# Eight attention units instead of ten ahead of the first theta tile, and two units placed between mix blocks

### What does this kernel compute?

```python
attn = softmax(where(mask, q @ k.T / sqrt(D), -1e9)) @ v       # B=4, H=8, S=576, D=64
# heads 0-3: 0 <= q-k < 32;  heads 4-7: 0 <= q-k < 128 and (q-k) % 4 == 0
x = attn.transpose(0, 2, 1, 3).reshape(B, S, 512)
theta = x @ w_theta
y = w_tok_r @ (x * cos(theta)) + w_tok_i @ (x * sin(theta))    # over the tokens of a batch
u = x + y
o = u + relu(u @ w_ch)
h = relu(o @ w_in);  a, v = h[..., :512], h[..., 512:]
out = (a * (w_spatial @ normalise(v) + b_spatial[:, None])) @ w_out
```

### Which lines change?

`EARLY` goes from 10 to 8: units 0 to 7 are scored ahead of batch 0's first theta tile, and units 8 and 9 move behind the front, between mix blocks. The `keep_warm` items behind units 5 to 8 go; in their place stand 4 between the drains of units 8 and 9 and 13 ahead of the first tile (28 in all, where there were 32). The loads of the `tok` weights are re-spaced, and only one chunk, not four, is split ahead of the tile. The loads of queries and keys for units 8 to 10 are put off until behind the front's first part. From there to the end of batch 1 every unit runs later in the list than it did; by the end of batch 1's mix the list has caught up.

```diff
-        EARLY = 10
+        EARLY = 8
...
-            if i in (EARLY, EARLY + 3):
+            if i in (EARLY, EARLY + 3, EARLY + 6):
                 return TURNED
...
-        order += step(3) + [("load_w", 2)] + step(4) + [("load_w", 3), ("load_w", 4)] + weigh("theta", 0, ahead=0)
-        order += step(5) + [("load_w", 5)] + weigh("theta", 1, ahead=0) + [("keep_warm", 2)] + step(6) + [("load_w", 6)] + weigh("theta", 2, ahead=0)
-        order += [("keep_warm", 2)] + step(7) + [("load_w", 7)] + weigh("theta", 3, ahead=0) + [("keep_warm", 2)] + step(8) + [("load_w", 8)] + weigh("tok", 0, ahead=0)
-        order += [("keep_warm", 2)] + step(9) + [("load_w", 9), ("x", 0, 0), ("keep_warm", 2)] + flow("turn", 8) + [("keep_warm", 5)] + flow("norm", 10) + [("load_w", 10)] + weigh("tok", 1, ahead=0)
-        order += [("load_w", 11), ("x", 0, 1), ("x", 0, 2)] + weigh("tok", 2, 3)
-        order += [("table",), ("keep_warm", 6), ("tile", 0, 0)] + weigh("tok", 4)
-        order += [("tile", 0, 1)] + flow("value", 7) + [("rotate", 0, 0), ("split", 0, 0)] + weigh("tok", 5)
-        order += [("tile", 0, 2)] + drain(11) + [("rotate", 0, 1), ("split", 0, 1)] + weigh("tok", 6)
-        order += [("tile", 0, 3), ("rotate", 0, 2), ("split", 0, 2), ("front", 0)] + weigh("tok", 7)
+        order += step(3) + [("load_w", 2)] + step(4) + [("load_w", 3)] + weigh("theta", 0, ahead=0)
+        order += step(5) + weigh("theta", 1, ahead=0) + step(6) + [("load_w", 4)] + weigh("theta", 2, ahead=0)
+        order += step(7) + [("load_w", 5)] + weigh("theta", 3, ahead=0) + drain(8) + [("load_w", 6), ("keep_warm", 4)] + drain(9)
+        order += [("load_w", 7), ("x", 0, 0), ("x", 0, 1), ("x", 0, 2), ("load_w", 8), ("load_w", 9), ("keep_warm", 13)] + weigh("tok", 0, ahead=0)
+        order += [("load_w", 10), ("table",), ("tile", 0, 0)] + weigh("tok", 1, ahead=0) + [("load_w", 11)] + weigh("tok", 2)
+        order += [("tile", 0, 1)] + flow("value", 7) + [("rotate", 0, 0), ("split", 0, 0)] + weigh("tok", 3, 4)
+        order += [("tile", 0, 2)] + drain(10) + [("rotate", 0, 1), ("split", 0, 1)] + weigh("tok", 5)
+        order += [("tile", 0, 3), ("rotate", 0, 2), ("split", 0, 2), ("front", 0)] + weigh("tok", 6, 7)
+        later = [("load_qk", EARLY + k) for k in range(SLOTS)]
+        order = [item for item in order if item not in later] + later
...
             if b == 0:
-                order += step(at) + [("mix", b, 2)] + step(at + 1) + [("mix", b, 3)] + step(at + 2) + step(at + 3) + [("mix", b, 4)]
-                order += flow("turn", at + 2) + flow("value", at + 1) + score_and_drain(at + 4) + flow("value", at + 2) + xs_of
-                order += [("exp", at + 4), ("mix", b, 5)] + step(at + 5)
+                order += step(at - 2) + [("mix", b, 2)] + step(at - 1) + [("mix", b, 3)] + step(at) + step(at + 1) + [("mix", b, 4)]
+                order += flow("turn", at) + flow("value", at - 1) + score_and_drain(at + 2) + flow("turn", at + 1) + flow("value", at)
+                order += [("exp", at + 2), ("mix", b, 5)] + flow("turn", at + 2) + flow("value", at + 1) + xs_of + score(at + 3)
+                order += flow("value", at + 2) + score(at + 4)
...
-                if i in (EARLY, EARLY + 3):
-                    pe.wait_ge(probsT_ready, EARLY + (i > EARLY))
+                if i in (EARLY, EARLY + 3, EARLY + 6):
+                    pe.wait_ge(probsT_ready, {EARLY: EARLY, EARLY + 3: EARLY + 1, EARLY + 6: FAR[0]}[i])
```

More of the change, by code:

```diff
@@ L282, in build @@
+        order = [item for item in order if item not in later] + later
         order += [("tile", 0, 4), ("rotate", 0, 3), ("split", 0, 3), ("front", 1)] + weigh("tok", 8)
-        order += drain(12) + [("rotate", 0, 4), ("split_lo", 0, 3), ("split", 0, 4), ("split_lo", 0, 4)]
-        order += [("front", 2)] + drain(13) + [("front", 3)] + [("front", 4)]
+        order += drain(11) + [("rotate", 0, 4), ("split_lo", 0, 3), ("split", 0, 4), ("split_lo", 0, 4)]
+        order += [("front", 2), ("front", 3), ("front", 4)]
@@ L285, in build @@
         order += [("mix", 0, j) for j in range(FRONT)]
-        at = EARLY
+        at = EARLY + 2
         for b in range(B - 1):
@@ L290, in build @@
             if b == 0:
-                order += step(at) + [("mix", b, 2)] + step(at + 1) + [("mix", b, 3)] + step(at + 2) + step(at + 3) + [("mix", b, 4)]
-                order += flow("turn", at + 2) + flow("value", at + 1) + score_and_drain(at + 4) + flow("value", at + 2) + xs_of
-                order += [("exp", at + 4), ("mix", b, 5)] + step(at + 5)
+                order += step(at - 2) + [("mix", b, 2)] + step(at - 1) + [("mix", b, 3)] + step(at) + step(at + 1) + [("mix", b, 4)]
+                order += flow("turn", at) + flow("value", at - 1) + score_and_drain(at + 2) + flow("turn", at + 1) + flow("value", at)
+                order += [("exp", at + 2), ("mix", b, 5)] + flow("turn", at + 2) + flow("value", at + 1) + xs_of + score(at + 3)
+                order += flow("value", at + 2) + score(at + 4)
             elif b == 1:
[L295 to L299, removed]
+                order += flow("score", at + 1) + flow("norm", at) + [("split", b, 1)] + flow("value", at - 2) + [("exp", at)]
+                order += turned(at - 1) + [("split", b, 2), ("mix", b, 0)]
+                order += flow("score", at + 2) + flow("norm", at + 1) + fetch(at - 1) + [("split", b, 3), ("exp", at + 1)] + turned(at) + [("mix", b, 1)]
+                order += flow("value", at - 1) + score(at + 2) + fetch(at) + turned(at + 1) + [("mix", b, 2)]
+                order += score(at + 3) + flow("value", at) + fetch(at + 1) + [("mix", b, 3)]
+                order += flow("value", at + 1) + xs_of + score(at + 4) + [("mix", b, 4)] + flow("value", at + 2) + score(at + 5)
             else:
@@ L305, in build @@
             order += [("tile", n, 0), ("tile", n, 1), ("rotate", n, 0), ("mix", b, 5 + (b == 0))]
-            order += weigh("ch") if n == B - 1 else turned(at + 2) + fetch(at + 2)
+            order += weigh("ch") if n == B - 1 else turned(at + 2) + fetch(at + 2) + ([] if b else flow("norm", at + 5))
             order += [("tile", n, 2), ("rotate", n, 1), ("tile", n, 3), ("rotate", n, 2)]
@@ L316, in build @@
                 else:
-                    order += turned(at + 4) + flow("score", at + 7) + flow("norm", at + 6)
+                    order += turned(at + 4) + flow("score", at + 6)
                 order += fetch(at + 4)
                 if b == 0:
-                    order += flow("value", at + 3) + [("exp", at + 6)]
+                    order += flow("value", at + 3) + [("exp", at + 5)]
                 order += [("mix", b, 7)]
```

### Where does the old version spend its time?

The page is one execution under the profiler, slowest core; times in us unless marked ns, Lnnn a source line. Parts: engine busy times, 40 slices in busy tenths (PEclk is TensorE's granted clock), DMA queues, the critical chain, the costliest instruction groups (busy, mean ns, idle before and its releaser), DMA issues.

```text
span 513.9 us, 10057 instructions
## 1 busy us (share of the span) xinstructions
PE 504.4 (98%) x4224; PEld 454.2 (88%) x4224; DVE 276.3 (54%) x497; ACT 220.1 (43%) x389; POOL 95.0 (18%) x65
## 2 busy tenths in 40 slices
PE   7899999999999999999999999999999999999997
PEld 3768888889989998999998999989989989989995
DVE  4888658696568435785156634354342373705250
ACT  3788724673256426553046432224223145314221
POOL 1676703038001711150004000000000000000000
PEclk9999999999999999999999999999999999999999
DMA  8994444138703420220041000100002000020002
GB/s 289 322 268 150 115 139 146 39 112 247 188 25 94 146 87 4 80 59 25 1 151 30 1 0 22 63 0 1 1 32 71 1 1 1 2 82 1 1 11 91
DMA packets 21196, 39.80 MB, mean 77 GB/s; under 512 B 2464, under 2 KB 7456, under 8 KB 21152
## 3 DMA queue, kind: packets, MB, share of 16 engines
q1 hardware_dynamic: 19056, 35.20, 23.0%
q10 hardware_dynamic: 2096, 3.97, 2.2%
HBM read 30.90 MB, written 8.26 MB: 76 GB/s over the span
## 4 chain that ended last, share of the span: by engine, by line
PE 94%; DVE 2%; POOL 1%; DMA 1%; ACT 1%; issue 1%; DVEq 0%
PE psum L1042 28%; PE psum L1044 27%; PE psum L1043 27%; PE psum L1036 4%; PE psum L996 2%; PE psum L1128 2%; PE psum L1072 2%; PE psum L1011 2%; PE psum L1162 1%; PE psum L989 1%; DMA near<-near_dram 1%; POOL z_lo L541 1%; POOL probs L530 0%; DVE rowmax L776 0%; DVE trig L834 0%
## 5 line engine op out<-in xcount | busy, mean ns | idle before, releaser
L1042 PE MATMUL psum<-w_tok_hi,z_hi 128*128 128x288 f32 x288 | 87.2, 303 | 0.2 <-POOL z_lo L541 0.2
L1043 PE MATMUL psum<-w_tok_lo,z_hi 128*128 128x288 f32 x288 | 84.8, 294 | 0.0
L1044 PE MATMUL psum<-w_tok_hi,z_lo 128*128 128x288 f32 x288 | 84.8, 294 | 0.0
L1042 PEld LDWEIGHTS psum<-w_tok_hi,z_hi 128*128 128x128 f32 x288 | 54.0, 188 | 1.6 <-issue 0.3
L1043 PEld LDWEIGHTS psum<-w_tok_lo,z_hi 128*128 128x128 f32 x288 | 54.1, 188 | 0.0
L1044 PEld LDWEIGHTS psum<-w_tok_hi,z_lo 128*128 128x128 f32 x288 | 54.0, 188 | 0.0
L1042 PE MATMUL psum<-w_sp_hi,vn_hi 128*128 128x288 f32 x128 | 38.5, 301 | 0.0
L530 POOL TENSOR_TENSOR probs<-probs,rden 128x576 f32<-128x576 f32 x24 | 27.9, 1163 | 53.9 <-DVE rden L800 53.9
L1042 PE MATMUL psum<-o_hi,w_in_hi 128*128 128x288 f32 x128 | 37.9, 296 | 0.0
L541 POOL TENSOR_TENSOR z_lo<-trig,z_hi 128x1152 fp32r<-128x1152 f32 (+1 forms) x11 | 28.7, 2605 | 49.6 <-ACT z_hi L626 49.5
L1043 PE MATMUL psum<-o_lo,w_in_hi 128*128 128x288 f32 x128 | 37.8, 295 | 0.0
(11 more groups left out here) (147 smaller groups left out, 1207.0 us busy)
## 6 DMA issues: line engine op xcount, KB each, us to landing
qk<-qk_dram SPq DMA_DIRECT2D x24, 416.0 KB, 4.9
vv<-v_dram SPq DMA_DIRECT2D x24, 288.0 KB, 5.1
stage<-w_dram SPq DMA_DIRECT2D x20, 256.0 KB, 3.0
out_dram<-result SPq DMA_DIRECT2D x16, 256.0 KB, 2.0
stage<-w_dram SPq DMA_DIRECT2D x14, 288.0 KB, 5.7
blocks_dram<-pblocks ACTq DMA_DIRECT2D x12, 288.0 KB, 2.7
probsT<-blocks_dram SPq DMA_DIRECT2D x36, 96.0 KB, 2.3
out_dram<-result SPq DMA_DIRECT2D x3, 128.0 KB, 2.3
```

Of the source, the lines that this page charges most:

```text
L1042: nc.tensor.matmul(out, sh, mh, start=(first and i == 0), stop=False)
L1043: nc.tensor.matmul(out, sh, ml, start=False, stop=False)
L1044: last = nc.tensor.matmul(out, sl, mh, start=False, stop=(final and i == len(steps) - 1))
```

### How long did it take before?

| | us |
|---|---|
| median of 3 runs | 516.1 (516.01 to 517.06) |
| the profiled execution | 516.04, span 513.9 |
| PE busy | 504.4 (98% of the span) |
| DVE busy | 276.3 (54%) |
| ACT busy | 220.1 (43%) |
| POOL busy | 95.0 (18%) |

### Faster or slower?

New time over old: 1.0152, so slower.

The kernel went from 516.06 to 523.93 us (medians), a ratio of 1.0152 with a 95% interval of 1.013 to 1.0174: 6.7 to 9.0 us slower, 7.9 in the middle. The span of the profiled execution grew by 8.5 us, from 513.9 to 522.4.

What follows compares the result with a forecast made beforehand. TensorE, busy for 98% of the span, was taken to bound the kernel. A first tile 3.5 to 4.6 us earlier, less 2.1 put off, saves about 1.9; with 0.3 allowed for new waits: 514.5 us, between 512.6 and 516.8.

Steps and rivals of the forecast that it cites:

- the opening: Up to batch 0's first theta tile, which started at 34.90 us: net 1.4 to 2.5 us saved, about 1.9.
- new waits: Waits the change would bring, at no one named place: 0.3 us allowed against the saving.
- two keep-warm pairs: Products removed ahead of unit 7's scores, 0.54 us each: between none and all of 1.1 us comes off.
- The first tile: Batch 0's first theta tile: starts between 30.3 and 31.4 us, 3.5 to 4.6 us earlier.
- work put off: Two score blocks, about 0.74 us each with masks, and one turn of 0.66: 2.1 us TensorE spends later.
- The tok splits and z parts on GpSimd: In the front: TensorE might wait about 1.5 us for them, part of the strongest way to slower.
- The other named risk: Ahead of batch 1's first theta tile: TensorE might wait about 1.5 us for the splits of x.

### Why was the prediction wrong?

It forecast 514.5 us: a gain of 1.4 to 2.5 us in the opening, since TensorE would do fewer products there, against 0.3 us for new waits. Measured were 523.93 against 516.06.

**The main cause.** The change lists one of the nine chunks of the tok weights for splitting ahead of the first theta tile where four were listed before. GpSimd then has six chunks of 1.4 us or more, not four, among the z parts of 2.4 us (the low halves of x·cos and x·sin) that the front needs. It is idle just behind the first tile (0.70 busy of 5 us from 35 to 40) and without a gap from 45.66 to 62.5 us. TensorE waits 3.4 us between that tile and the front's end (1.8 for the last chunks, 1.0 for VectorE's `rotate`, 0.6 for z parts), and the granted clock then falls to 0.51 for 3.4 us. With the chunks' splits put back where they were, and all else of the change kept, the kernel took 520.0 us, in a second set of runs 519.82, the clock stayed at 1.00, and the front ended 4.5 us earlier: about 5.1 of the 7.9 us by the ratios. The late splits alone, put into the kernel before, made it 1.2 to 2.8 us slower.

**What was bounding the opening.** The prediction took the steps of units 5 to 7 to be paced by TensorE at least in part, and let between none and all of two keep-warm pairs (1.1 us) come off. The scores of unit 7 began at 23.70 us against 23.30, and 5.40 us behind those of unit 5 against 5.57: 0.17 us came off. Taking four such pairs out of the kernel before changed its time by a ratio of 1.0006 (0.998 to 1.0032). The products had filled waits: TensorE's waits for GpSimd's division in the opening were 2.5 us before and 3.7 in the changed kernel. A unit's way through VectorE, ScalarE and GpSimd set the pace; the prediction had read those engines' shares of 90% from 22 to 26 us, and still left room for all of the 1.1 us.

**The first tile.** It was forecast 3.5 to 4.6 us earlier and came 2.3 us earlier, since the two turns and value products behind unit 7 also wait for that chain (unit 6 is turned at 28.00, 4.3 us after unit 7's scores began). The 2.1 us of work put off, two score blocks and one turn, is what the list does put off there, so the opening's net gain was 0.1 us, not 1.4 to 2.5.

**The new waits.** This is the step that turned the sign: 0.3 us was allowed, and 5.8 us went between the first tile and the front's end and 2.6 us between batch 1's first tile and the first channel product. The tok splits and z parts on GpSimd were named as a risk, at about 1.5 us, but left out of the forecast. GpSimd's full 5 us behind the first tile (35 to 40 us) were read as a level that the moved chunks would meet. They were for the most part those very chunks, three of them from 35.77 us, as GpSimd's timeline of the kernel before shows (start, length, line, what, how many):

```profile
35.77 5.63 POOL L537 TENSOR_TENSOR w_tok_lo<-stage,w_tok_hi 128x576 fp32r<-128x576 f32 x3
...
49.32 1.43 POOL L537 TENSOR_TENSOR w_tok_lo<-stage,w_tok_hi 128x576 fp32r<-128x576 f32 x1
...
53.19 1.45 POOL L537 TENSOR_TENSOR w_tok_lo<-stage,w_tok_hi 128x576 fp32r<-128x576 f32 x1
...
56.94 1.41 POOL L537 TENSOR_TENSOR w_tok_lo<-stage,w_tok_hi 128x576 fp32r<-128x576 f32 x1
59.55 2.27 POOL L537 TENSOR_TENSOR w_tok_lo<-stage,w_tok_hi 128x576 fp32r<-128x576 f32 x1 [1.20 <-ACT w_tok_hi L637]
```

The last four stand among and behind the z parts, and TensorE did not wait for them. Six in that place made it wait.

**The other named risk.** A wait for the splits of x ahead of batch 1's first tile did not come: at 91.80 us TensorE ran on without a gap.

**What stays open.** With the splits early the kernel is still 2.7 us (1.7 to 3.8) slower than before the change. In its profiled execution, 4.7 us longer than that of the kernel before, 1.2 us are lost by the end of the front, put-off work counted, and the rest behind batch 1's first tile. Its trace shows a wait of 0.9 us in the front for the last z part, 0.4 ahead of a mix block and 0.4 ahead of the last tile of batch 1, where VectorE's angles and rotate come late, and 1.8 us at two value products that need rows fetched through DMA. With the list behind the front put back to the old order it took 520.5 us: some of these waits went, those at value products stayed at 1.9 us, and catching up made new ones. The chain of waits leads from the longer wait at a value product to sends to DRAM (last section), but no run took these waits away alone, so what they cost and why the sends were slow stays open.

### What carries over to other kernels?

The products that keep TensorE warm filled its waits here; before counting them as time to be had, look at what the engine waits for between them. When work is moved from a stage, look at where each engine's part of it lands: an engine with a share of 18% over the span was the one that TensorE waited for in a stretch of 17 us. And an idle spell that a change opens on one engine is a place to ask where its work went: here it came back where it was waited for.

### What did the runs show that was not expected?

A wait of 1.8 us in the front lengthened what stood behind it in the front: with 0.40 us of PE busy in the 2.2 us from 58.60, the granted clock was 0.51 for the 3.4 us that followed, half of the 2.4 GHz, and the products there took 0.24 us each instead of 0.13. With the wait filled by products the clock stayed at 1.00. The Trainium skill has this on the page "TensorE: Matmul & The Clock Gate", in "What's actually happening": a gate passes only part of the clock's pulses, by how busy the engine has been recently. The trace agrees: 0.51 behind the wait, 1.00 with the wait filled. What the low clock cost the whole kernel stays open, since with the wait filled it took 523.8 us against 523.93.

The waits at value products that stayed open reach back through a send to DRAM. In the kernel with the tok splits put back early, the chain of waits runs to TensorE's longest such wait (1.40 us, ended at 136.64) through the sends of two units to DRAM and the fetch of the second:

```profile
119.61 6.82 DMA blocks_dram<-pblocks
...
126.88 0.79 DVE pblocks L794
127.69 2.93 DMA blocks_dram<-pblocks
...
131.48 5.06 DMA probsT<-blocks_dram
...
136.64 0.92 PE psum L1039 x24
```

VectorE transposes a unit into one buffer (`pblocks`), from which it is sent. It could transpose the next unit at 126.88 only after the send of the unit before had landed, 6.82 us after 119.61: 3.74 us of VectorE's idle time ended there. In the kernel before the longest such wait of VectorE from 95 to 145 us was 1.18 us. Why that send took so long was not tried.
